# Reordering the first blocks of a fused linear-attention and two-MoE kernel, and loading part of the weights' high halves by casting transfers

## What was changed

Weight chunks 6 to 15 of the first dense pair are no longer loaded raw by SyncE and rounded by ScalarE: a transfer issued by GpSimd reads the float32 weights and writes fp32r to WH (`cast_raw`). Chunks 6 to 9 are issued among GpSimd's first accumulating transfers, 10 to 15 behind its products of blocks 1, 3 and 5. ScalarE's negated copies for chunks 6 to 9 are regrouped, and the first of them moves behind the high part of the first pair of results. VectorE's work on blocks 0 to 3 is written out in another order: the scans of attention chunks 6 and 7 move behind the first quadratics, and the correction and quotient of blocks 0 and 1 ahead of chunk 5's masks; in the four blocks behind them the scaled q and state of chunk 6 come before the correction and quotient of blocks 2 and 3. On ScalarE the decay of chunk 6 moves behind the activations of blocks 2 and 3.

```diff
--- before.py
+++ after.py
@@ -34,10 +34,10 @@
 RATIONAL_EPS = 1e-6
 FREE = BLOCKS - FB
 AT_ONCE = 6
-LATER = {4: (11, 12, 13), 5: (14, 15)}
+CASTS = {1: (10, 11), 3: (12, 13), 5: (14, 15)}
 Q = 16
 LAID = 8
-SPLITS1 = {2: (6,), 3: (7, 8), 5: (9,), 7: (10, 11), 9: (12,), 11: (13, 14), 13: (15,)}
+SPLITS1 = {3: (6, 7), 5: (8, 9), 7: (10, 11), 9: (12,), 11: (13, 14), 13: (15,)}
 SPLITS2 = {86: (0,), 88: (1,), 90: (2,), 92: (3,), 94: (4, 5), 96: (6, 7), 98: (8, 9), 100: (10, 11), 102: (12, 13),
            104: (14, 15)}
 BY_DVE = (0, 1, 2, 3, 4)
@@ -85,6 +85,7 @@
         s_a = [ctx.enter_context(nc.semaphore(f"s_a{i}")) for i in range(EARLY)]
         s_kq = [ctx.enter_context(nc.semaphore(f"s_kq{i}")) for i in range(EARLY)]
         s_w = [ctx.enter_context(nc.semaphore(f"s_w{f}")) for f in range(FB)]
+        s_cast = [ctx.enter_context(nc.semaphore(f"s_cast{f}")) for f in range(FB)]
         s_wl = [ctx.enter_context(nc.semaphore(f"s_wl{f}")) for f in range(FB)]
 
         w_at = -(-nc.sbuf_base // 32) * 32
@@ -197,8 +198,14 @@
                 e.wait_ge(S["w_neg"], FB + BY_DMA.index(f) + 1 if m else f + 1)
                 e.dma_start(WL[:, f, :], w[m, f], accum_op=ALU.add).then_inc(s_wl[f], 16)
 
+            def cast_raw(f):
+                e.dma_start(WH[:, f, :], w[0, f]).then_inc(s_cast[f], 16)
+
             for f in range(AT_ONCE):
                 add_raw(0, f)
+                if f in (3, 4):
+                    cast_raw(2 * f)
+                    cast_raw(2 * f + 1)
             for n in range(BLOCKS):
                 t1, t2, _, _ = work(n, 1)
                 e.wait_ge(S["h_k"], n + 1)
@@ -215,8 +222,10 @@
                 else:
                     e.wait_ge(S["g_made"], n // 2)
                 e.tensor_tensor(t2, t2, t1, ALU.mult).then_inc(S["q_made"], 1)
-                for f in SPLITS1.get({0: n + 1, 2: n if n == 2 else None, 3: n}.get(n % SPT), ()):
+                for f in SPLITS1.get({0: n + 1, 3: n}.get(n % SPT), ()):
                     add_raw(0, f)
+                for f in CASTS.get(n, ()):
+                    cast_raw(f)
                 for f in SPLITS2.get(n - 1, ()):
                     if f in BY_DMA:
                         add_raw(1, f)
@@ -284,10 +293,7 @@
             load_w(0, 5)
             load_alpha(5)
             load_kq(5)
-            load_w(0, 6)
             load_v(5)
-            for f in range(7, 11):
-                load_w(0, f)
             load_alpha(6)
             for c in range(SPT, STEPS):
                 if c + 2 < STEPS:
@@ -295,8 +301,6 @@
                     load_v(c + 2)
                 if c + 3 < STEPS:
                     load_alpha(c + 3)
-                for f in LATER.get(c, ()):
-                    load_w(0, f)
                 lay_x(c)
                 if c % SPT == 0 and c >= 12:
                     i = (c - 12) // SPT
@@ -604,11 +608,14 @@
                 e.activation(XA[0:ROWS, :, 0, :], Y4[0:ROWS, :, :], ACT.Copy).then_inc(S["x_high"], 1)
 
             def w_high(m, f):
-                e.wait_ge(s_w[f], 16 * (m + 1))
+                e.wait_ge(s_w[f], 32 if m and f < AT_ONCE else 16)
                 e.activation(WH[:, f, :], (LOW if by_engine(m, f) else RAW)[:, f, :], ACT.Copy).then_inc(S["w_high"], 1)
 
             def w_neg(m, f):
-                e.wait_ge(S["w_high"], m * FB + f + 1)
+                if m or f < AT_ONCE:
+                    e.wait_ge(S["w_high"], m * AT_ONCE + f + 1)
+                else:
+                    e.wait_ge(s_cast[f], 16)
                 e.activation(WL[:, f, :], WH[:, f, :].bitcast(F32), ACT.Copy, scale=-1.0).then_inc(S["w_neg"], 1)
 
             def rational(n):
@@ -707,7 +714,6 @@
 
             def split(n):
                 for f in SPLITS1.get(n, ()):
-                    w_high(0, f)
                     w_neg(0, f)
 
             rational(0)
@@ -716,15 +722,15 @@
             rational(1)
             x_high(SPT)
             copy_kt(SPT + 1)
-            inverse_decay(SPT + 2)
             invert(0)
-            split(2)
             rational(2)
             rational(3)
-            split(3)
+            inverse_decay(SPT + 2)
             for n in range(SPT, FREE, SPT):
                 c = SPT + n // SPT
                 g_high(n - 4)
+                if n == SPT:
+                    split(3)
                 invert(n - 2)
                 x_high(c)
                 if c + 1 < STEPS:
@@ -872,7 +878,7 @@
                                 ALU.subtract).then_inc(S["x_low"], 1)
 
             def w_low(f):
-                e.wait_ge(S["w_high"], FB + f + 1)
+                e.wait_ge(S["w_high"], AT_ONCE + f + 1)
                 e.tensor_tensor(WL[:, f, :], LOW[:, f, :], WH[:, f, :].bitcast(F32),
                                 ALU.subtract).then_inc(S["w_low"], 1)
 
@@ -963,31 +969,49 @@
             mask(SPT, 1)
             mask(SPT, 0)
             decayed_k(SPT + 1)
-            for n in range(0, FREE, SPT):
+            newton_a(SPT + 1)
+            newton_b(SPT + 1)
+            decayed_q(SPT + 1)
+            cubic(0)
+            decayed_state(SPT + 1)
+            quadratic(0)
+            cubic(1)
+            x_low(SPT)
+            quadratic(1)
+            scan(SPT + 2)
+            correction(0)
+            quotient(0)
+            mask(SPT + 1, 1)
+            mask(SPT + 1, 0)
+            corrected(0)
+            decayed_k(SPT + 2)
+            cubic(2)
+            quadratic(2)
+            cubic(3)
+            quadratic(3)
+            scan(SPT + 3)
+            for n in range(SPT, FREE, SPT):
                 c = SPT + n // SPT
-                if n:
-                    g_low(n - 4)
+                g_low(n - 4)
                 if c + 1 < STEPS:
                     newton_a(c + 1)
                     newton_b(c + 1)
-                if n:
-                    correction(n - 2)
-                    quotient(n - 2)
-                if c + 1 < STEPS:
+                if n == SPT:
                     decayed_q(c + 1)
-                if n == 0:
-                    scan(SPT + 2)
+                    decayed_state(c + 1)
+                correction(n - 2)
+                quotient(n - 2)
+                if n > SPT and c + 1 < STEPS:
+                    decayed_q(c + 1)
                 cubic(n)
-                if c + 1 < STEPS:
+                if n > SPT and c + 1 < STEPS:
                     decayed_state(c + 1)
                 quadratic(n)
-                if n:
-                    corrected(n - 2)
+                corrected(n - 2)
                 cubic(n + 1)
                 x_low(c)
                 quadratic(n + 1)
-                if n:
-                    g_low(n - 2)
+                g_low(n - 2)
                 if c + 3 < STEPS:
                     scan(c + 3)
                 if c + 1 < STEPS:
```

## What the kernel has to compute

```python
# attention: q, k, v, alpha are (4, 8, 768, 48)
for t in range(S):
    state = alpha[:, :, t, :, None] * state + einsum('bhd,bhe->bhde', k[:, :, t], v[:, :, t])
    y[:, :, t] = einsum('bhd,bhde->bhe', q[:, :, t], state)
# first pair: x (3072, 384), w_in (384, 2048), w_out (2048, 384)
h = x @ w_in
P = a[0] + a[1] * h + a[2] * h**2 + a[3] * h**3
Q = 1.0 + abs(b[0]) * abs(h) + abs(b[1]) * h**2
x = (P / (Q + 1e-06)) @ w_out
# second pair: same shapes
h = x @ w_in
x = (h * tanh(log1p(exp(min(h, 20.0))))) @ w_out      # with h itself where h > 20
```

## Where the time went without the edit

| | before |
|---|---|
| median of 3 runs, us | 932.51 (931.13 to 932.95) |
| the profiled execution's own time, us | 933.46 |
| its span, us | 931.7 |
| TensorE busy, us (share) | 909.4 (98%) |
| VectorE busy | 868.5 (93%) |
| ScalarE busy | 672.8 (72%) |
| GpSimd busy | 151.0 (16%) |
| mean granted TensorE clock | 0.994 |

### Profiler output for the unedited kernel

One profiled execution on the slowest core, in us unless ns is written; L12 is line 12 of the kernel. 1 busy time (PEld: TensorE's weight loads), 2 busy tenths in 40 slices (PEclk: granted clock), 3 DMA queues, 4 the chain that ended last, 5 costly groups with the idle time before them and its releaser, 6 DMA issues.

```text
span 931.7 us, 14164 instructions
## 1 busy us (share of the span) xinstructions
PE 909.4 (98%) x5146; PEld 739.7 (79%) x5146; DVE 868.5 (93%) x1020; ACT 672.8 (72%) x848; POOL 151.0 (16%) x141
## 2 busy tenths in 40 slices
PE   8988999999999999999999999999999999999997
PEld 7766788777888878787888878888888888888886
DVE  7798999999999999999889999999999999999996
ACT  4698988877888887788798997665565555655553
POOL 2233322222222222222323221000000000000000
PEclk9989999999999999999999999999999999999999
DMA  9976522223222422310213485010010010000000
GB/s 253 288 172 152 118 69 64 56 57 89 56 57 77 111 60 65 90 46 18 86 69 119 117 188 102 1 68 1 1 68 1 5 64 1 34 0 1 35 1 34
DMA packets 40389, 67.38 MB, mean 72 GB/s; under 512 B 5120, under 2 KB 23552, under 8 KB 40320
## 3 DMA queue, kind: packets, MB, share of 16 engines
q1 hardware_dynamic: 36288, 55.60, 20.8%
q0 software_dynamic: 3888, 10.62, 6.7%
q10 hardware_dynamic: 144, 0.26, 0.1%
HBM read 49.16 MB, written 9.44 MB: 63 GB/s over the span
## 4 chain that ended last, share of the span: by engine, by line
PE 66%; DVE 14%; issue 7%; ACT 7%; DMA 3%; POOL 2%; SPq 0%; DVEq 0%; ACTq 0%; POOLq 0%
PE PS L475 10%; PE PS L477 10%; PE PS L476 10%; PE PS L495 9%; PE PS L496 9%; PE PS L497 9%; DVE T L918 3%; DMA LD<-akq 3%; DVE T L928 2%; POOL T L217 2%; PE PS L360 2%; DVE GL L933 1%; DVE T L910 1%; ACT T L639 1%; DVE T L882 1%
## 5 line engine op out<-in xcount | busy, mean ns | idle before, releaser
L475 PE MATMUL PS<-X,WH 128*128 128x512 f32 x576 | 229.2, 398 | 6.5 <-DVE T L889 4.2
L495 PE MATMUL PS<-GH,WH 128*128 128x512 f32 x570 | 223.1, 391 | 3.8 <-DVE GL L933 3.2
L477 PE MATMUL PS<-X,WL 128*128 128x512 f32 x576 | 225.2, 391 | 0.0
L476 PE MATMUL PS<-X,WH 128*128 128x512 f32 x576 | 225.1, 391 | 0.0
L496 PE MATMUL PS<-GL,WH 128*128 128x512 f32 x570 | 222.5, 390 | 0.0
L497 PE MATMUL PS<-GH,WL 128*128 128x512 f32 x570 | 222.5, 390 | 0.0
L655 ACT ACTIVATE GH<-T 128x1024 fp32r<-128x1024 f32 x96 | 101.5, 1057 | 134.0 <-DVE T L928 133.8
L217 POOL TENSOR_TENSOR T<-T 128x512 f32<-128x512 f32 x96 | 123.5, 1290 | 351.7 <-DVE T L918 133.3
L475 PEld LDWEIGHTS PS<-X,WH 128*128 128x128 f32 x576 | 108.4, 188 | 32.1 <-issue 6.1
L495 PEld LDWEIGHTS PS<-GH,WH 128*128 128x128 f32 x570 | 107.5, 189 | 28.2 <-DVE GL L933 4.6
L477 PEld LDWEIGHTS PS<-X,WL 128*128 128x128 f32 x576 | 108.5, 188 | 22.9
(11 more groups left out here) (95 smaller groups left out, 1026.8 us busy)
## 6 DMA issues: line engine op xcount, KB each, us to landing
RAW<-w SPq DMA_DIRECT2D x27, 384.0 KB, 6.7
WL<-w POOLq DMA_DIRECT2D x27, 384.0 KB, 6.3
LD<-akq SPq DMA_DIRECT2D x20, 448.0 KB, 4.0
X<-XA SPq DMA_DIRECT2D x40, 144.0 KB, 2.7
x<-XO SPq DMA_DIRECT2D x6, 768.0 KB, 3.5
QK<-x SPq DMA_DIRECT2D x6, 768.0 KB, 4.4
LD<-akq SPq DMA_DIRECT2D x20, 224.0 KB, 4.5
V<-v SPq DMA_DIRECT2D x21, 192.0 KB, 4.5
```

The source lines that it names most:

```text
L475: e.matmul(h, WH[:, f, wk], XH[:, b, k, :], start=k == 0, stop=False)
L476: e.matmul(h, WH[:, f, wk], XL[:, b, k, :], start=False, stop=False)
L477: last = e.matmul(h, WL[:, f, wk], XH[:, b, k, :], start=False, stop=k == KT - 1)
L495: e.matmul(bank[j], WH[:, f, wj], GH[:, b, :], start=start, stop=False)
```

## A guess before measuring

Before 109.8 us VectorE's stream was taken to bound the kernel, from 120 us TensorE; terms of 1.9, 1.8 and 0.8 us sum to 4.5 us, with 928.3 us expected, 8 chances in 10 between 924.0 and 932.6.

## On the chip

The kernel needs nearly the same time, 0.2% less.

| | before | after |
|---|---|---|
| median, us | 932.43 (930.85 to 934.02, 20 runs) | 930.38 (928.26 to 934.71, 20 runs) |
| the profiled execution's own time, us | 933.46 | 929.24 |
| its span, us | 931.7 | 927.4 |
| TensorE, VectorE, ScalarE, GpSimd busy, us | 909.4, 868.5, 672.8, 151.0 | 906.3, 868.9, 664.8, 157.7 |
| mean granted TensorE clock | 0.994 | 0.998 |

The ratio of after to before is 0.998, with a 95% interval of 0.9973 to 0.9987: faster by 2.05 us, half of the 4.2 us forecast, and inside the stated range.

The account below looks back on a forecast made before the run.

Parts of the forecast that it names:

- the stated range: Whole kernel: 8 chances in 10 that the time is between 924.0 and 932.6 us.
- VectorE's stream sets the time up to TensorE's start, and TensorE behind it: Before 109.8 us: the time falls by as much as VectorE's work comes earlier; from 120 us TensorE is always busy.
- The wait of 1.94 us for chunk 6's input goes: VectorE at 44.7 us: scan behind first cubics and quadratics, no five weight loads ahead of its input; about 1.9 us go.
- The wait of 1.84 us for chunk 8's input goes, since its release, the scaled q of chunk 6, moves ahead, and no weight loads share its queue: VectorE at 73.7 us: scaled q comes before a correction and quotient, input queue without weight loads; about 1.8 us go.
- the forecast's second reason: For chunk 8's input: no weight loads share its queue; part of the claim of about 1.8 us.
- ScalarE's relief is worth 0.8 us: ScalarE loses ten copies of 0.74 us; VectorE's waits for it are small, 0.52 and 0.72 us; 0.8 us counted.
- The sum: VectorE's stream before TensorE's start: 1.9 + 1.8 + 0.8 = 4.5 us earlier.
- The casting transfers lengthen the 4.99 us wait by 7 us and give 935 us: Ahead of TensorE's start: casting transfers queue before accumulating ones and GpSimd's products; wait grows about 7 us; slower 0.13.

## Afterwards

### Why the forecast had the direction and twice the size

**Main cause of the outcome.** The change makes the kernel 2.05 us faster (932.43 to 930.38 us) because, in the first 120 us, where VectorE and ScalarE and not yet TensorE set the pace, VectorE no longer waits for the inputs of the scans of chunks 6, 7 and 8 and less for ScalarE. In a trace of before at its median time these waits were:

```profile
44.96 1.53 DVE L800 TENSOR_TENSOR_SCAN DEC<-LD,ONES 112x128 f32<-112x128 f32 x4 [2.38 <-DMA LD<-akq]
...
50.15 1.37 DVE L800 TENSOR_TENSOR_SCAN DEC<-LD,ONES 112x128 f32<-112x128 f32 x4 [0.31 <-DMA LD<-akq]
...
73.24 1.37 DVE L800 TENSOR_TENSOR_SCAN DEC<-LD,ONES 112x128 f32<-112x128 f32 x4 [1.52 <-DMA LD<-akq]
```

This puts VectorE 4.75 us ahead at 89 us (the start of its low part of the activations of blocks 6 and 7). About half is given back before TensorE is full: in a trace of the changed kernel at its median time by a new wait of 2.23 us for the input of chunk 9's scan, after which the lead is 2.43 us and stays so for the 800 us that are left.

**"VectorE's stream sets the time up to TensorE's start, and TensorE behind it": right.** In the pair of traces at their median times all of the difference arises before 120 us: from VectorE's low part of blocks 24 and 25 (start at 190.15 against 187.70 us) to the last (921.89 against 919.45) the lead is 2.4 to 2.5 us. In another trace of the changed kernel it still fell by 0.46 us behind that.

**"The wait of 1.94 us for chunk 6's input goes": right.** It went with the new orders alone, with raw loads still in place. It went with the casting transfers alone too (ratio to before 1.0047, so slower), but there the next three scans waited 1.36, 2.77 and 1.23 us.

**"The wait of 1.84 us for chunk 8's input goes, since its release, the scaled q of chunk 6, moves ahead, and no weight loads share its queue": the wait went, but the move had a price of 1.0 us that the forecast put at nothing.** With the scaled q put back behind the correction and quotient, chunk 8's scan still did not wait: its input was wanted 4.7 us after issue, as before (4.8), but landed in 4.7 us and not in 6.3. This fits the forecast's second reason, though it is one trace, and with the scaled q early the same transfer took 6.2 us. The move itself cost 1.0 us: it releases GpSimd's product into VectorE's correction and quotient, all three reading SBUF alone, and the quotient takes 2.29 us for 1.28. The Trainium skill states this rule, "SBUF — State Buffer", section "SBUF: two separate sides": a VectorE operation with two inputs from SBUF and a GpSimd operation that reads SBUF exclude one another for a whole instruction, whichever starts first. The trace agrees: the product issued at 60.81 us ends 1.1 us behind the correction's end at 61.80, and the quotient ends 1.1 us behind the product's end at 62.92.

**"ScalarE's relief is worth 0.8 us": too small.** From before to after, VectorE's waits for ScalarE fall by 1.5 us up to 91 us: 1.83 us for the third activation of a block (h's linear term) and for GH went, and 0.35 us ahead of a correction came. With the new orders alone VectorE waits 2.0 us for those two, and starts GL (the low part of the activations) of blocks 6 and 7 at 91.05 us; with the casting transfers as well it waits for neither and starts at 88.93. So in the new orders the casting transfers are worth 2.1 us at that place. The forecast read two of the waits in the kernel before (0.52 and 0.72 us), counted 0.8 of them and left out those for GH.

**The sum: right at 89 us, partly by luck, and wrong at the end.** Forecast 4.5 us, measured there 4.75, by other terms: 4.2 us of waits for inputs went (forecast 3.7), 1.5 us of waits for ScalarE (forecast 0.8), and the longer quotient took 1.0 us back (forecast nothing), 4.7 in all.

The step that failed is the first one, that the time falls by as much as VectorE's stream comes earlier, with no new wait between 89 us and TensorE's start. The forecast put the input of chunk 9's scan at nothing. It is issued behind the k, q and v of chunk 8, so behind chunk 7's scaled q, and moved ahead with VectorE's stream. But VectorE now wants it 4.9 us after the issue, for 5.7 before, because its waits for ScalarE on the way are gone, and the transfer took 5.1 to 7.1 us (before: 4.7 and 5.2). In three traces of the changed kernel VectorE waited 0.90, 2.23 and 0.17 us for it, in the two of before not at all.

Where it waited least, another loss took over, behind a wait that is not new. TensorE waited 2.0 and 2.1 us for the accumulated low part of weight chunk 13 before, and waits 2.4 to 3.2 us now; that transfer did move with the rest, as forecast. But in the third trace TensorE came back from it at 1.2 GHz (granted clock 0.50 from 106 to 108 us), VectorE then waited 2.56 us for ScalarE where it waited 1.33 at full clock, and the lead fell by 1.2 us.

On one chip, where before took 933.60 us, the changed kernel took 930.10 us, with chunk 9's input issued first 928.57 us, and with weight chunk 13 sent earlier 928.67 us: each loss is likely worth about 1.5 us, though the intervals overlap. Taken off the result's 930.38 us, one of them gives 928.9, near the forecast's 928.3 us. On that chip the changed kernel was already 3.5 us ahead of before, so its ratios are not set beside the forecast's. The two losses were not removed together.

**"The casting transfers lengthen the 4.99 us wait by 7 us and give 935 us" (the strongest way to the other side): did not happen.** The transfer took 5.15 us. In the old orders the casting transfers alone did give 935.74 us, but by other ways: waits for the inputs of three scans, which put VectorE 1.5 us behind, and a stretch of TensorE at a granted clock of 0.50, which took another 1.3 us.

**The single traces.** The forecast's rows came from an execution 1.0 us above the median of before, and the first trace after from one 1.1 us below its own. Read alone, that pair (spans 4.3 us apart) would have confirmed a forecast of 4.2 us, by luck of the two executions.

**Open.** How often the clock falls behind TensorE's wait, and why, is not known: it did in one of three traces of the changed kernel, in neither of before, and in five of the six traces of the kernels with a part put back or moved. Nor is it known why the gain differs by chip: on the one the changed kernel took 930.17 us for 932.11 of before, on the other 930.10 for 933.60. Nor why the transfer of chunk 9's input took 5.1 us in one execution and 7.1 in another.

### What to carry to other kernels

Where a start-up stretch is bound by an engine that feeds the main one, removing its waits moves everything behind them onto transfers that were just in time: follow each queue to the next input in line, look how long before its use it is issued, and count what is left. What counts is the stretch from issue to use, not the time of either: here both came earlier, and the stretch shrank by 0.8 us. Count every wait for an engine that is relieved: here 1.8 us in the stretch, of which 0.8 were counted. Before a release is moved ahead, ask what it starts on another engine: here a product that shared SBUF with VectorE, for 1.0 us. For gains of 0.2%, take the trace of an execution whose own time is the median, or several.

### What the runs showed of the hardware that was not expected

- A GpSimd product of 1.27 us and a VectorE quotient of 1.28 us became 2.11 and 2.29 us when they overlapped, both on SBUF alone; beside a VectorE operation that reads PSUM the product was not longer.
- TensorE's clock behind a similar wait is not the same from one execution to the next: granted 1.00 behind an idle time of 3.2 us in one trace of the changed kernel, 0.50 behind 2.4 us in another. With chunk 9's input first it was 1.00 behind 2.4 us in one trace and 0.50 behind 2.3 us in the other.
- One execution, of the kernel with chunk 9's input first, had a granted clock of 0.944 on average, 0.95 in nearly all stretches of the span; yet it took 931.28 us, against 927.96 us of another at 0.998. The 5% lower clock over the whole span came with 0.4% more time, and of these 3.3 us 1.1 were there by blocks 10 and 11 (112.26 for 111.17 us), behind a stretch at 0.50.
- One transfer, chunk 9's input of 224 KB at the same place of the program, took 4.7 and 5.2 us from issue to landing in two traces of before, and 5.8, 7.1 and 5.1 us in three of the changed kernel.
